# Two DMA queues, an early identity, zero matmuls and VectorE low parts in the front of a clustered-attention and MoE kernel

## The chip, the cores and the metric

The kernel runs on one core of one Trainium2 chip. The metric is the device time of one execution in microseconds; the profile's rows count from the first instruction of the profiled execution.

## The reference

Clustered attention feeds a mixture of experts, and that feeds a dense layer pair, all in float32:

```
q, k, v: (2, 8, 768, 64); centroids: (8, 16, 64)
q_assign, k_assign = argmax over the 16 centroids of the normalised q, k
mask = q_assign == k_assign
scores = where(mask, q @ k.T / 8, -1e9); attn = softmax(scores); x = attn @ v
x: (1536, 512) -> top-1 of 8 experts, relu(x @ w1[e]) @ w2[e], with two gates
-> h = x @ w_in; (h * sigmoid(1.702 h)) @ w_out
```

## The kernel before, in words

The attention is worked in eight pairs of heads (both heads of a pair fill the 128 partitions); a pair has 12 tiles of 128 queries. Each value that goes into a large matmul is split into a high part and a low part (low = x - high). Engines run instruction lists of their own and meet in semaphores.

For each pair n: `load(n)` on SyncE (line 375) fetches q, k and v rows into `qn`, `kn`, `vn`. TensorE turns them in four groups of three 128x128 transposes (`transposed`, 696; the instruction is on line 692). ScalarE copies each group out of PSUM into `x32` (`out_32`, 1031). VectorE casts it into `hi_t` (`high`, 1295) and GpSimd subtracts into `lo_t` (`low`, 555). TensorE multiplies `x32` with the turned centroids `cent_t` (`clusters`, 708, 24 matmuls of 32 columns on line 718). VectorE and GpSimd turn the products into one-hot rows (`cluster_maxima` 1304, `value_clusters` 561, `pick_clusters` 1318). TensorE turns those (`masks`, 722), and ScalarE copies them out into `onehot_t` (`mask_out`, 1045, which raises `t_done`). SyncE copies high, low and one-hot rows within SBUF into the stacks `qa`, `qb`, `ka`, `kb` (`stack`, 386: six row copies a head on line 399, two mask rows a head on 402 and 403). `scores` (731) multiplies the stacks: two matmuls on `qa`, `ka` (738) and, after a wait for the mask rows, two on `qb`, `kb` (742).

Order in the front (pair 0). SyncE: centroids twice (417, 418), `load(0)`, `load(1)`, four loads of the gate weights into `fold` (423, each raising `s_wg` by 16), two fills from `zeros` (425, 426), `stack(0)`, then the loop of later pairs. GpSimd: constants (508 to 537; the identity `ident` is filled at 508 and finished at 524), low parts of pair 0 (570), `value_clusters(0)`, `split_v(0)` (high and low parts of v). VectorE: zeros, the centroids' norms and scaling (1271 to 1285), their copy out of PSUM (1290), `high(0, j)`, the cluster steps of pair 0, the maxima of tiles 0 and 1. ScalarE: a square root for the centroids, four `out_32`, `mask_out(0)`, the exponentials of tile 0.

TensorE waits for all constants (line 694), then:

```
770:             for j in range(4):
771:                 transposed(0, j, None, bank=2 + j)
772:             pe.wait_ge(s_cstep, 7)
773:             tr(ps[:, 7, 0:P], cent[:, :, :].rearrange("p a d -> p (a d)")).then_inc(s_cent_t, 1)
774:             pe.wait_ge(s_cent_ok, 1)
775:             for part in range(3):
776:                 clusters(0, part, None)
777:             masks(0, (c_read, 1))
778:             scores(0, 0, 0, stacks=0)
779:             scores(1, 1, 0)
780:             transposed(1, 0, (t_done, 1))
...
857:             pe.wait_ge(s_wg, 64)
858:             for i in range(PAIRS):
859:                 body(i)
```

The body works tile by tile: transposes of probabilities (`probs_t`), the scores of a later tile, the products with the values, and, at fixed tiles, steps of the next pair. The functions that the change touches:

Of the kernel before, what the change touches and what calls it, by code (L numbers as in the profile page):

```python
# [12 lines left out]
P = 128  # L13
# [14 lines left out]
def clustered_attention_moe_mlp(nc, q, k, v, centroids, w_gate, w_output_gate, w1, w2, w_in, w_out, out):  # L28
# [5 lines left out]
    T = S // P  # L34
# [44 lines left out]
    with ctx:  # L79
# [3 lines left out]
        def sem(name):  # L83
            return ctx.enter_context(nc.semaphore(name))
# [139 lines left out]
        s_const = sem("s_const")  # L224
        s_zero = sem("s_zero")
# [145 lines left out]

        @block.sync
        def _(sp):

            def load(i):

                par, b, hp = i % 2, i // PPB, i % PPB
                if i >= 2:
                    sp.wait_ge(x_ready, (i - 1) * 4)
                    sp.wait_ge(v_done, 2 * (i - 1))  # L380
                for h in range(2):
                    for src, dst, s in ((q_v, qn, s_q), (k_v, kn, s_k)):
                        sp.dma_start(dst[par][:, :, h * D:(h + 1) * D], src[b, 2 * hp + h]).then_inc(s[par], 16)
                sp.dma_start(vn[par][:, :, :], v_v[b, :, 2 * hp:2 * hp + 2]).then_inc(s_v[par], 16)

            def stack(n):

                par = n % 2
                sp.wait_ge(l_done, 4 * n + 4)
                if n >= 2:  # L390
                    sp.wait_ge(s_ready, (n - 1) * TPP)

                def parts(h):
                    rows = slice(h * D, h * D + D)
                    for dst, src in (
                        (qa[par][h][0:D, :], hi_t[0]), (qa[par][h][D:P, :], lo_t[0]), (qb[par][h][0:D, :], hi_t[0]),
                        (ka[par][h][0:D, :], hi_t[1]), (ka[par][h][D:P, :], hi_t[1]), (kb[par][h][0:D, :], lo_t[1]),
                    ):
                        sp.dma_start(dst.bitcast(F32), src[rows, :].bitcast(F32)).then_inc(s_stack[par][h], 16)

                def mask_rows(h):
                    sp.dma_start(qb[par][h][D:D + C, :].bitcast(F32), onehot_t[h * C:h * C + C, :].bitcast(F32)).then_inc(s_mask[par][h], 16)
                    sp.dma_start(kb[par][h][D:D + C, :].bitcast(F32), onehot_t[(2 + h) * C:(3 + h) * C, :].bitcast(F32)).then_inc(s_mask[par][h], 16)

                parts(0)
                if n == 0:

                    sp.wait_ge(t_done, n + 1)
                    mask_rows(0)
                    parts(1)  # L410
                else:
                    parts(1)
                    sp.wait_ge(t_done, n + 1)
                    mask_rows(0)
                mask_rows(1)

            sp.dma_start(cent[:, 0, :], centroids.rearrange("h c d -> (h c) d")).then_inc(s_cent, 16)
            sp.dma_start(cent[:, 1, :], centroids.rearrange("h c d -> (h c) d")).then_inc(s_cent, 16)
            load(0)
            load(1)  # L420
# [6 lines left out]
            stack(0)  # L427
# [79 lines left out]
        def _(pool):  # L507
            last = nc.gpsimd.memset(ident[:], 0.0)
# [15 lines left out]
            nc.gpsimd.affine_select(out=ident[:], in_=ident[:], compare_op=ALU.not_equal, fill=1.0, base=0, pattern=[[-1, P]], channel_multiplier=1).then_inc(s_const, 1)  # L524
            nc.gpsimd.affine_select(out=fold[:, :, 0:D], in_=fold[:, :, 0:D], compare_op=ALU.not_equal, fill=1.0, base=0, pattern=[[0, H], [-1, D]], channel_multiplier=1).then_inc(s_const, 1)
            pool.wait_ge(s_const, 3)
            nc.gpsimd.tensor_copy(ident_b[:], ident[:])
# [27 lines left out]
            def low(n, j):  # L555

                wait_apart(pool, h_done, 4 * n + j + 1)
                cols = slice((j % 2) * GQ, (j % 2 + 1) * GQ)
                nc.gpsimd.tensor_tensor(lo_t[j // 2][:, cols], x32[j // 2][:, cols], hi_t[j // 2][:, cols].bitcast(F32), ALU.subtract).then_inc(l_done, 1)

            def value_clusters(n):

                wait_apart(pool, c_read, n + 1)
                nc.gpsimd.tensor_tensor(
                    cval[:, :, :].rearrange("p t (a c) -> p (t a) c", c=C), ceq[:, :, :].rearrange("p t (a c) -> p (t a) c", c=C),
                    rev[:, :].unsqueeze(1).to_broadcast([P, 4 * T, C]), ALU.mult,
                ).then_inc(c_val, 1)

            for j in range(4):
                low(0, j)  # L570
            value_clusters(0)
# [118 lines left out]
        def _(pe):  # L690
# [3 lines left out]
            pe.wait_ge(s_const, 8)  # L694
# [75 lines left out]
            for j in range(4):  # L770
                transposed(0, j, None, bank=2 + j)
            pe.wait_ge(s_cstep, 7)
            tr(ps[:, 7, 0:P], cent[:, :, :].rearrange("p a d -> p (a d)")).then_inc(s_cent_t, 1)
            pe.wait_ge(s_cent_ok, 1)
            for part in range(3):
                clusters(0, part, None)
            masks(0, (c_read, 1))
            scores(0, 0, 0, stacks=0)
# [247 lines left out]
        def _(act):  # L1026

            act.wait_ge(s_cstep, 1)
# [40 lines left out]
            nc.scalar.activation(warm[:, 0:1], zeros[:, 0:1], ACT.Exp)  # L1069
            mask_out(0)  # L1070
            exps(0, 0, 0)
# [182 lines left out]
        def _(dve):  # L1254
# [37 lines left out]
            dve.wait_ge(s_const, 8)  # L1292
# [60 lines left out]
            for j in range(4):  # L1353
                high(0, j)
            cluster_maxima(0, 0)
            cluster_maxima(0, 1)
# [299 lines left out]
```

## Time and profile before

| | |
|---|---|
| median of 3 runs | 801.15 us (799.76 to 804.41) |
| the profiled execution | 799.89 us, span 798.4 us |
| mean granted TensorE clock | 0.987 |
| TensorE busy | 748.6 us, 94% of the span |
| VectorE, ScalarE, GpSimd busy | 426.7, 371.9, 165.6 us |
| DMA moved | 86.36 MB |

Times are microseconds unless marked ns. PE is TensorE, DVE VectorE, ACT ScalarE, POOL GpSimd; SPq is SyncE's queue, whose rows give the time that issuing a DMA takes. L692 is line 692. In rows of the chain a piece has start, length, what it is, and how many instructions were merged. In rows of the timeline the bracket at the end gives the idle time before the instruction and what ended it. PEclk is the granted clock as a share of 2.4 GHz. A row of windows has the stretch, its length, the busy time (and count) of TensorE, or of PE, PEld, DVE, ACT and POOL, then PEclk, the DMA engines' mean busy share and the GB/s that they moved.

### The profile page before, as it was taken

To read this page: it belongs to the slowest core of one execution; us is meant where nothing else is said; L and a number is where in the kernel's file an instruction comes from. 1 tells how busy PE (TensorE), PEld (TensorE's weight loads), DVE (VectorE), ACT (ScalarE), POOL (GpSimd) and SP (SyncE) were. 2 spreads that over 40 slices of the span, in tenths; PEclk is the share of its full clock that TensorE was granted. 3 is DMA by queue.
4 is the path that set the end of the run, shared out by engine and by line. 5 is a ranking of instruction groups with operands and counts; after the bars stand their busy time and mean duration, and the time that the engine had idled before them with its cause. 6 is when DMAs were issued, how large, how long until landed. Compare 5 with 4: busy or idle time off the path is not lost.

```text
span 798.4 us, 11944 instructions
## 1 busy us (share of the span) xinstructions
PE 748.6 (94%) x4099; PEld 645.2 (81%) x4099; DVE 426.7 (53%) x791; ACT 371.9 (47%) x707; POOL 165.6 (21%) x253
## 2 busy tenths in 40 slices
PE   4799999999999988689999999999999999999994
PEld 3699999998999976567878787878888888888883
DVE  4678888889889856354645565463322221221221
ACT  2577877877778844454746474552111011011010
POOL 5223332332636963100101010100001000020001
PEclk9999999999999999989999999999999999999998
DMA  8684453643627345865464536060000000010001
GB/s 179 153 188 97 92 132 93 154 112 91 178 62 210 114 169 132 245 236 198 135 249 153 203 123 237 14 212 1 1 0 29 25 0 1 1 54 0 1 1 53
DMA packets 61330, 86.36 MB, mean 108 GB/s; under 512 B 32576, under 2 KB 34768, under 8 KB 60752
## 3 DMA queue, kind: packets, MB, share of 16 engines
q1 hardware_dynamic: 55728, 75.23, 33.4%
q0 software_dynamic: 3376, 6.35, 2.3%
q10 hardware_dynamic: 2160, 3.93, 1.8%
q8 instruction: 38, 0.62, 0.3%
q14 instruction: 28, 0.23, 0.1%
HBM read 56.01 MB, written 9.05 MB: 81 GB/s over the span
## 4 chain that ended last, share of the span: by engine, by line
PE 82%; DVE 4%; ACT 3%; issue 3%; DMA 2%; ACTq 2%; POOL 1%; SPq 1%; another core or an unknown queue 0%; DVEq 0%; POOLq 0%
PE ps L980 16%; PE ps L692 11%; PE ps L766 8%; PE ps L995 5%; PE ps L997 5%; PE ps L996 5%; PE ps L742 4%; PE ps L738 4%; PE ps L910 4%; PE ps L912 3%; PE ps L911 3%; PE ps L718 3%; PE ps L897 2%; PE ps L898 2%; PE ps L899 2%
## 5 line engine op out<-in xcount | busy, mean ns | idle before, releaser
L1240 ACT ACTIVATE g<-ps 128x512 f32<-128x512 f32 x48 | 28.7, 598 | 205.4 <-PE ps L980 205.4
L1621 DVE CAST gt_h<-g 128x512 fp32r<-128x512 f32 x48 | 20.5, 427 | 179.7 <-ACT g L1240 179.7
L1365 DVE TENSOR_TENSOR pt_l<-ps,pt_h 128x384 fp32r<-128x384 f32 x192 | 97.9, 551 | 32.5 <-ACT pt_h L1078 31.1
L1078 ACT CAST pt_h<-ps 128x384 fp32r<-128x384 f32 x192 | 84.4, 486 | 31.1 <-PE ps L692 30.9
L1330 DVE TENSOR_REDUCE nmax<-ps 128x1 f32<-128x768 f32 x96 | 90.9, 947 | 6.0 <-PE ps L742 5.9
L1055 ACT ACTIVATE probs<-ps,nmax 128x768 f32<-128x768 f32 x96 | 88.3, 920 | 6.5 <-DVE nmax L1330 6.0
L692 PE MATMUL ps<-ident,probs 128*128 128x128 f32 x576 | 83.2, 276 | 1.6 <-DVE pt_l L1365 0.7
L980 PE MATMUL ps<-x2t_h,wl 128*128 128x512 f32 x192 | 74.9, 390 | 0.3 <-DVE wl L1538 0.3
L995 PE MATMUL ps<-wh,gt_l 128*128 128x512 f32 x192 | 74.8, 390 | 0.0
L980 PE MATMUL ps<-x2t_h,wh 128*128 128x512 f32 x192 | 74.7, 389 | 0.0
L980 PE MATMUL ps<-x2t_l,wh 128*128 128x512 f32 x192 | 74.7, 389 | 0.0
L997 PE MATMUL ps<-wh,gt_h 128*128 128x512 f32 x192 | 74.7, 389 | 0.0
L996 PE MATMUL ps<-wl,gt_h 128*128 128x512 f32 x192 | 74.7, 389 | 0.0
L692 PEld LDWEIGHTS ps<-ident,probs 128*128 128x128 f32 x576 | 66.7, 141 | 9.7 <-DVE pt_l L1365 3.0
L766 PE MATMUL ps<-pt_h,vs 128*128 128x384 f32 x192 | 68.9, 359 | 0.0
L766 PE MATMUL ps<-pt_l,vs 128*128 128x384 f32 x192 | 64.7, 337 | 0.0
L897 PE MATMUL ps<-wh,ht_l 128*128 128x512 f32 x128 | 54.4, 425 | 8.6 <-issue 5.1
L910 PE MATMUL ps<-wh,xt_l 128*128 128x512 f32 x128 | 53.9, 421 | 6.9 <-DVE xt_l L1484 6.8
L738 PE MATMUL ps<-ka,qa 128*128 128x384 f32 x192 | 58.1, 384 | 1.2 <-DMA kb<-lo_t 1.2
L1538 DVE TENSOR_TENSOR wl<-raw,wh 128x1024 fp32r<-128x1024 f32 x36 | 42.6, 1221 | 25.6 <-ACT wh L1151 25.6
L1533 DVE TENSOR_TENSOR wl<-raw,wh 128x1024 fp32r<-128x1024 f32 x36 | 42.6, 1221 | 24.5 <-ACT wh L1146 24.4
L681 POOL DMA_INDIRECT out<-zeros,row_token x3 | 3.0, 995 | 245.1 <-ACT zeros L1250 157.5
(198 smaller groups left out, 1504.1 us busy)
## 6 DMA issues: line engine op xcount, KB each, us to landing
raw<-in_moe_w SPq DMA_DIRECT2D x32, 1024.0 KB, 7.9
ka<-hi_t SPq DMA_DIRECT2D x32, 192.0 KB
raw<-in_moe_w_in SPq DMA_DIRECT2D x4, 1024.0 KB, 6.9
raw<-in_moe_w_out SPq DMA_DIRECT2D x4, 1024.0 KB, 6.7
xg<-xs ACTq DMA_DIRECT2D x15, 256.0 KB
qn<-in_q SPq DMA_DIRECT2D x16, 192.0 KB, 3.7
kn<-in_k SPq DMA_DIRECT2D x16, 192.0 KB, 3.9
vn<-in_v SPq DMA_DIRECT2D x8, 384.0 KB, 5.2
```

The source lines that it names most:

```text
L692: return nc.tensor.transpose(dst, src, ident[0:src.shape[0], :] if src.shape[0] < P else ident[:, :])
L738: nc.tensor.matmul(ps[:, bank + half, 0:GQ], qa[par][h][:, rows], ka[par][h][:, half * GQ:(half + 1) * GQ], start=True, stop=False)
L766: last = nc.tensor.matmul(ps[:, 6, 0:GQ], vs[par][:, h * T + c, :], src[gp][:, c, :], start=(c == 0 and src is pt_h), stop=(c == T - 1 and ...
L910: nc.tensor.matmul(ps[:, half, :], xt_l[:, c, :], wh[slot][:, w], start=(c == 0), stop=False)
L980: last = nc.tensor.matmul(ps[:, f % 2, :], a[c // 2][:, w], b[:, c, cols], start=first, stop=(c == DC - 1 and a is wh and b is x2t_h))
L995: nc.tensor.matmul(ps[:, 4 + j, :], gt_l[f % 2][:, tok], wh[slot][:, w], start=(f == 0), stop=False)
L996: nc.tensor.matmul(ps[:, 4 + j, :], gt_h[f % 2][:, tok], wl[slot][:, w], start=False, stop=False)
L997: last = nc.tensor.matmul(ps[:, 4 + j, :], gt_h[f % 2][:, tok], wh[slot][:, w], start=False, stop=(f == FC2 - 1))
L1055: nc.scalar.activation(probs[s % 2][:, :].rearrange("p (a n) -> p a n", a=2), halves(score_bank(s)), ACT.Exp, bias=nmax[:, s % 4:s % 4 + 1 ...
L1078: nc.scalar.copy(pt_h[g % 2][:, half * GT:(half + 1) * GT, t3 * P:(t3 + 1) * P], ps[:, 4 + half, 0:GQ].rearrange("p (c n) -> p c n", c=GT) ...
L1330: nc.vector.reduce_max(nmax[:, s % 4:s % 4 + 1], halves(score_bank(s)), AX.XY, negate=True).then_inc(m_ready, 1)
L1365: nc.vector.tensor_tensor(pt_l[g % 2][at_p], ps[:, 4 + half, 0:GQ].rearrange("p (c n) -> p c n", c=GT), pt_h[g % 2][at_p].bitcast(F32), AL ...
```

## The change

In the front, SyncE loads only q (pair 0, half of the centroids, pair 1) and ScalarE's queue takes the other half of the centroids and the k loads. The stack copies of pair 0 are divided in the same way, the q rows on SyncE and the k rows on ScalarE. The loads of v for pairs 0 and 1, the gate weights and the two fills stand on SyncE behind the stack of pair 0. GpSimd makes the identity first, with a semaphore of its own. TensorE waits for the identity alone in place of all constants, turns the centroids between q and k, and multiplies zeros at four places (3, 1, 5 and 3 matmuls of 128 x 256, into PSUM bank 6). VectorE makes the low parts of pair 0 and its cluster values, which GpSimd did. Later pairs keep the order of their steps. The diff, cut:

```diff
--- before.py
+++ after.py
...
+        def load_heads(eng, view, bufs, signals, i):
+            par, b, hp = i % 2, i // PPB, i % PPB
+            for h in range(2):
+                eng.dma_start(bufs[par][:, :, h * D:(h + 1) * D], view[b, 2 * hp + h]).then_inc(signals[par], 16)
+        def query_rows(eng, n, h):
+            par, rows = n % 2, slice(h * D, h * D + D)
+            for dst, src in ((qa[par][h][0:D, :], hi_t[0]), (qa[par][h][D:P, :], lo_t[0]), (qb[par][h][0:D, :], hi_t[0])):
+                eng.dma_start(dst.bitcast(F32), src[rows, :].bitcast(F32)).then_inc(s_stack[par][h], 16)
+        def key_rows(eng, n, h):
+            par, rows = n % 2, slice(h * D, h * D + D)
+            for dst, src in ((ka[par][h][0:D, :], hi_t[1]), (ka[par][h][D:P, :], hi_t[1]), (kb[par][h][0:D, :], lo_t[1])):
+                eng.dma_start(dst.bitcast(F32), src[rows, :].bitcast(F32)).then_inc(s_stack[par][h], 16)
+        def query_mask(eng, n, h):
+            par = n % 2
+            eng.dma_start(qb[par][h][D:D + C, :].bitcast(F32), onehot_t[h * C:h * C + C, :].bitcast(F32)).then_inc(s_mask[par][h], 16)
+        def key_mask(eng, n, h):
+            par = n % 2
+            eng.dma_start(kb[par][h][D:D + C, :].bitcast(F32), onehot_t[(2 + h) * C:(3 + h) * C, :].bitcast(F32)).then_inc(s_mask[par][h], 16)
         @block.sync
         def _(sp):
+            def load_values(i):
+                par, b, hp = i % 2, i // PPB, i % PPB
+                sp.dma_start(vn[par][:, :, :], v_v[b, :, 2 * hp:2 * hp + 2]).then_inc(s_v[par], 16)
             def load(i):
-                par, b, hp = i % 2, i // PPB, i % PPB
-                if i >= 2:
-                    sp.wait_ge(x_ready, (i - 1) * 4)
-                    sp.wait_ge(v_done, 2 * (i - 1))
-                for h in range(2):
-                    for src, dst, s in ((q_v, qn, s_q), (k_v, kn, s_k)):
-                        sp.dma_start(dst[par][:, :, h * D:(h + 1) * D], src[b, 2 * hp + h]).then_inc(s[par], 16)
-                sp.dma_start(vn[par][:, :, :], v_v[b, :, 2 * hp:2 * hp + 2]).then_inc(s_v[par], 16)
+                sp.wait_ge(x_ready, (i - 1) * 4)
+                sp.wait_ge(v_done, 2 * (i - 1))
+                load_heads(sp, q_v, qn, s_q, i)
+                load_heads(sp, k_v, kn, s_k, i)
+                load_values(i)
             def stack(n):
-                par = n % 2
                 sp.wait_ge(l_done, 4 * n + 4)
                 if n >= 2:
                     sp.wait_ge(s_ready, (n - 1) * TPP)
-                def parts(h):
-                    rows = slice(h * D, h * D + D)
-                    for dst, src in (
-                        (qa[par][h][0:D, :], hi_t[0]), (qa[par][h][D:P, :], lo_t[0]), (qb[par][h][0:D, :], hi_t[0]),
-                        (ka[par][h][0:D, :], hi_t[1]), (ka[par][h][D:P, :], hi_t[1]), (kb[par][h][0:D, :], lo_t[1]),
-                    ):
-                        sp.dma_start(dst.bitcast(F32), src[rows, :].bitcast(F32)).then_inc(s_stack[par][h], 16)
-                def mask_rows(h):
-                    sp.dma_start(qb[par][h][D:D + C, :].bitcast(F32), onehot_t[h * C:h * C + C, :].bitcast(F32)).then_inc(s_mask[par][h], 16)
-                    sp.dma_start(kb[par][h][D:D + C, :].bitcast(F32), onehot_t[(2 + h) * C:(3 + h) * C, :].bitcast(F32)).then_inc(s_mask[par][h], 16)
-                parts(0)
-                if n == 0:
-                    sp.wait_ge(t_done, n + 1)
-                    mask_rows(0)
-                    parts(1)
-                else:
-                    parts(1)
-                    sp.wait_ge(t_done, n + 1)
-                    mask_rows(0)
-                mask_rows(1)
+                for h in range(2):
+                    query_rows(sp, n, h)
+                    key_rows(sp, n, h)
+                sp.wait_ge(t_done, n + 1)
+                for h in range(2):
+                    query_mask(sp, n, h)
+                    key_mask(sp, n, h)
+            load_heads(sp, q_v, qn, s_q, 0)
             sp.dma_start(cent[:, 0, :], centroids.rearrange("h c d -> (h c) d")).then_inc(s_cent, 16)
-            sp.dma_start(cent[:, 1, :], centroids.rearrange("h c d -> (h c) d")).then_inc(s_cent, 16)
-            load(0)
-            load(1)
+            load_heads(sp, q_v, qn, s_q, 1)
+            sp.wait_ge(l_done, 4)
+            query_rows(sp, 0, 0)
+            sp.wait_ge(t_done, 1)
+            query_mask(sp, 0, 0)
+            query_rows(sp, 0, 1)
+            query_mask(sp, 0, 1)
+            load_values(0)
+            load_values(1)
             for half in range(2):
                 for n, w in enumerate((w_gate, w_output_gate)):
                     sp.dma_start(fold[half * D:(half + 1) * D, :, D + n * E:D + (n + 1) * E], w.rearrange("(h d) e -> d h e", d=D)).then_inc(s_wg, 16)
             sp.wait_ge(s_zero, 1)
             sp.dma_start(xs[E * REGION:E * REGION + TILE, :], zeros[:, :]).then_inc(s_fill, 16)
             sp.dma_start(row_info.rearrange("(p r) c -> p (r c)", p=P), zeros[:, 0:2 * (E * REGION + TILE) // P]).then_inc(s_fill, 16)
-            stack(0)
             for i in range(PAIRS - 1):
                 if i + 2 < PAIRS:
                     load(i + 2)
@@ -505,7 +525,9 @@
         @block.gpsimd
         def _(pool):
-            last = nc.gpsimd.memset(ident[:], 0.0)
+            nc.gpsimd.memset(ident[:], 0.0).then_inc(s_ident, 1)
+            pool.wait_ge(s_ident, 1)
+            nc.gpsimd.affine_select(out=ident[:], in_=ident[:], compare_op=ALU.not_equal, fill=1.0, base=0, pattern=[[-1, P]], channel_multiplier=1).then_inc(s_ident, 1)
             nc.gpsimd.memset(fold[:, :, 0:D], 0.0)
             nc.gpsimd.memset(before[:], 1.0)
             nc.gpsimd.memset(ones[:], 1.0)
@@ -521,10 +543,10 @@
             nc.gpsimd.memset(gap_b[:, :, :], 0.0)
             nc.gpsimd.iota(ibuf[:, 1, 0:NTHR], pattern=[[TILE, NTHR]], base=0, channel_multiplier=0).then_inc(s_const, 1)
             pool.wait_ge(s_const, 1)
-            nc.gpsimd.affine_select(out=ident[:], in_=ident[:], compare_op=ALU.not_equal, fill=1.0, base=0, pattern=[[-1, P]], channel_multiplier=1).then_inc(s_const, 1)
             nc.gpsimd.affine_select(out=fold[:, :, 0:D], in_=fold[:, :, 0:D], compare_op=ALU.not_equal, fill=1.0, base=0, pattern=[[0, H], [-1, D]], channel_multiplier=1).then_inc(s_const, 1)
-            pool.wait_ge(s_const, 3)
-            nc.gpsimd.tensor_copy(ident_b[:], ident[:])
+            pool.wait_ge(s_const, 2)
+            pool.wait_ge(s_ident, 2)
+            nc.gpsimd.tensor_copy(ident_b[:], ident[:]).then_inc(s_const, 1)
             nc.gpsimd.affine_select(out=fold[:, :, 0:D], in_=fold[:, :, 0:D], compare_op=ALU.not_equal, fill=1.0, base=-D, pattern=[[0, H], [-1, D]], channel_multiplier=1).then_inc(s_const, 1)
             nc.gpsimd.affine_select(out=before[:], in_=before[:], compare_op=ALU.is_gt, fill=0.0, base=0, pattern=[[1, P]], channel_multiplier=-1).then_inc(s_const, 1)
@@ -566,9 +588,6 @@
                     rev[:, :].unsqueeze(1).to_broadcast([P, 4 * T, C]), ALU.mult,
                 ).then_inc(c_val, 1)
-            for j in range(4):
-                low(0, j)
-            value_clusters(0)
             split_v(0)
             def sums(g):
@@ -691,7 +710,10 @@
             def tr(dst, src):
                 return nc.tensor.transpose(dst, src, ident[0:src.shape[0], :] if src.shape[0] < P else ident[:, :])
-            pe.wait_ge(s_const, 8)
+            def idle(n):
+                for _ in range(n):
+                    nc.tensor.matmul(ps[:, 6, 0:2 * P], zeros[:, 0:P], zeros[:, 0:2 * P], start=True, stop=True)
             def transposed(n, j, free, bank=7):
@@ -767,14 +789,22 @@
                 if part == GT - 1:
                     last.then_inc(pv_done, 1)
-            for j in range(4):
+            pe.wait_ge(s_zero, 1)
+            idle(3)
+            pe.wait_ge(s_ident, 2)
+            for j in range(2):
                 transposed(0, j, None, bank=2 + j)
             pe.wait_ge(s_cstep, 7)
             tr(ps[:, 7, 0:P], cent[:, :, :].rearrange("p a d -> p (a d)")).then_inc(s_cent_t, 1)
+            for j in range(2, 4):
+                transposed(0, j, None, bank=2 + j)
+            idle(1)
             pe.wait_ge(s_cent_ok, 1)
             for part in range(3):
                 clusters(0, part, None)
+            idle(5)
             masks(0, (c_read, 1))
+            idle(3)
             scores(0, 0, 0, stacks=0)
             scores(1, 1, 0)
             transposed(1, 0, (t_done, 1))
@@ -1025,6 +1055,9 @@
         @block.scalar
         def _(act):
+            act.dma_start(cent[:, 1, :], centroids.rearrange("h c d -> (h c) d")).then_inc(s_cent, 16)
+            for n in range(2):
+                load_heads(act, k_v, kn, s_k, n)
             act.wait_ge(s_cstep, 1)
             nc.scalar.activation(cents[:, 1:2], cents[:, 0:1], ACT.Sqrt).then_inc(s_cstep, 1)
@@ -1067,7 +1100,13 @@
                 out_32(0, j, True, bank=2 + j)
             act.wait_ge(s_zero, 1)
             nc.scalar.activation(warm[:, 0:1], zeros[:, 0:1], ACT.Exp)
+            act.wait_ge(l_done, 4)
+            key_rows(act, 0, 0)
             mask_out(0)
+            act.wait_ge(t_done, 1)
+            key_mask(act, 0, 0)
+            key_rows(act, 0, 1)
+            key_mask(act, 0, 1)
             exps(0, 0, 0)
             def probs_high(tile, half):
@@ -1289,7 +1328,6 @@
                 src = ps[rows, 7, 0:P].rearrange("p (a h c) -> p a h c", h=2, c=C)[:, :, h, :]
                 last = nc.vector.tensor_copy(cent_t[rows, :, cols], src)
             last.then_inc(s_cent_ok, 1)
-            dve.wait_ge(s_const, 8)
             C0 = 1
             def high(n, j):
@@ -1352,7 +1390,16 @@
             for j in range(4):
                 high(0, j)
+                dve.wait_ge(h_done, j + 1)
+                cols = slice((j % 2) * GQ, (j % 2 + 1) * GQ)
+                nc.vector.tensor_tensor(lo_t[j // 2][:, cols], x32[j // 2][:, cols], hi_t[j // 2][:, cols].bitcast(F32), ALU.subtract).then_inc(l_done, 1)
             cluster_maxima(0, 0)
+            dve.wait_ge(c_read, 1)
+            dve.wait_ge(s_const, 8)
+            nc.vector.tensor_tensor(
+                cval[:, :, :].rearrange("p t (a c) -> p (t a) c", c=C), ceq[:, :, :].rearrange("p t (a c) -> p (t a) c", c=C),
+                rev[:, :].unsqueeze(1).to_broadcast([P, 4 * T, C]), ALU.mult,
+            ).then_inc(c_val, 1)
             cluster_maxima(0, 1)
             pick_clusters(0)
             maxima(0, 0)
```

## Rows read from the trace of the kernel before

**Rows 1.** Part 4 of the page: the chain that ended last, shares by engine

```profile
PE 82%; DVE 4%; ACT 3%; issue 3%; DMA 2%; ACTq 2%; POOL 1%; SPq 1%; another core or an unknown queue 0%; DVEq 0%; POOLq 0%
```

**Rows 2.** The chain in order of time, 0 to 70 us: start, length, what

```profile
3.42 3.76 DMA qn<-in_q
...
7.32 3.02 PE ps L692 x13
...
10.87 5.34 PE ps L718 x24
...
17.54 1.00 POOL cval L564
...
23.14 2.12 DMA kb<-onehot_t
...
28.48 0.87 PE ps L692 x3
...
30.50 0.98 PE ps L692 x9
...
38.51 1.71 PE ps L718 x16
...
50.96 0.63 PE ps L753 x6
```

**Rows 3.** Timeline, 0 to 6 us: the loads and the centroids' chain

```profile
1.09 0.39 SPq L417 DMA_DIRECT2D cent<-in_centroids  x1
...
2.00 0.70 SPq L383 DMA_DIRECT2D qn<-in_q  x1
...
3.62 0.17 DVE L1271 MEMSET cent_t<- 128x128 f32 x1 [1.54 <-DMA cent<-in_centroids]
...
5.49 0.29 DVE L1285 TENSOR_SCALAR cent<-cent,cents 128x128 f32<-128x128 f32 x1
```

**Rows 4.** Windows, TensorE: length, PE busy (instructions), PEclk, DMA share, GB/s

```profile
11.80:12.80 1.00, 1.00 (x6) 1.00 1.07 302
...
338.00:340.00 2.00, 0.00 (x0) 1.00 0.98 353
...
342.00:344.00 2.00, 1.00 (x3) 0.50 1.07 423
...
348.00:350.00 2.00, 2.00 (x12) 1.00 0.54 160
```

**Rows 5.** Part 5 of the page, groups of instructions: VectorE's low parts of weights

```profile
L1533 DVE TENSOR_TENSOR wl<-raw,wh 128x1024 fp32r<-128x1024 f32 x36 | 42.6, 1221 | 24.5 <-ACT wh L1146 24.4
```

**Rows 6.** Timeline, 10 to 50 us: VectorE and GpSimd

```profile
10.85 2.80 DVE L1302 CAST hi_t<-x 128x384 fp32r<-128x384 f32 x4
...
11.37 4.09 POOL L559 TENSOR_TENSOR lo_t<-x,hi_t 128x384 fp32r<-128x384 f32 x4 [5.24 <-DVE hi_t L1302]
...
19.87 0.88 DVE L1326 TENSOR_SCALAR onehot<-onehot 128x192 bf16<-128x192 bf16 x1
...
48.65 0.21 DVE L1326 TENSOR_SCALAR onehot<-onehot 128x192 bf16<-128x192 bf16 x1
```

**Rows 7.** Timeline, 12 to 22 us: SyncE's issues, the masks and their copy

```profile
12.07 0.64 SPq L423 DMA_DIRECT2D fold<-in_moe_w_output_gate  x1
...
15.49 0.53 SPq L399 DMA_DIRECT2D qa<-hi_t  x1
...
20.85 0.82 PE L728 MATMUL ps<-ident_b,onehot 128*64 128x128 bf16 x6 [4.65 <-DVE onehot L1326]
...
21.71 0.79 ACT L1051 CAST onehot_t<-ps 64x768 fp32r<-64x768 bf16 x1 [9.56 <-PE ps L728]
```

**Rows 8.** Windows 25 to 30; landing of line 423; GB/s in 40 slices, 7 to 15

```profile
25.00:30.00 5.00, 4.45 (x15) 3.98 (x16) 2.01 (x3) 2.02 (x5) 0.00 (x0) 1.00 0.99 213
...
DMA to landing us min/median/max: 3.3/3.7/4.5
...
GB/s 227 282 271 371 399 370 310 301 287 274 246 241 232 220 216 220 218 216 216 218 216 232 211 255 264 269 300 338 338 252 140 76 59 40 42 331 317 297 325 309
```

More of the change, by code:

```diff
@@ L224, in clustered_attention_moe_mlp @@
         s_const = sem("s_const")
+        s_ident = sem("s_ident")
         s_zero = sem("s_zero")
```

## The prediction

> **What bounds the kernel now.** I read the shares of the chain of waits first, then the chain in order of time over the first 40 us, then the timeline of the same stretch. The chain lies on TensorE for 82% of the span [rows 1]: from the first pair's loop on, whatever delays TensorE delays the end. The change touches only what comes before that loop, and a few steps inside it not at all, so the quantity to forecast is one instant: B, when TensorE starts the loop body. Before, B is 28.48 us, the first transposes of probabilities [rows 2]. The chain ahead of it is: loads of queries until 7.18, 13 transposes at 7.32, 24 cluster matmuls from 10.87 to 16.22, a chain of small cluster operations with one on GpSimd (17.54), the mask copies whose last lands at 25.27, scores, maximum, exponentials [rows 2]. At the end every microsecond of B is a microsecond of time, with one correction for TensorE's pace, below.
>
> The profiled execution took 799.89 us at a span of 798.4, so 1.5 us lie around the span; it is 1.3 us under the median of the runs, 801.15, and I make the sum against 799.89.
>
> **Part 1, the loads and the centroids.** The old SyncE order is centroids twice, then q and k in turn; the first q load is issued at 2.00 and the centroids at 1.09, and the centroids' chain, which starts when they land at 3.62, ends with the scaling at 5.49 (0.29 long, so 5.78): 2.16 us from landing to ready [rows 3]. New: the two q loads of pair 0 go first on SyncE and k goes on ScalarE's queue. The first q load moves from 2.00 to about 1.09, 0.9 us, and there is one load less between the two q's, so q can land at about 6.2 where it was 7.18. But half of the centroids (SyncE's) is now third, issued at about 2.5, and moves behind 384 KB of queries. Bounds for its landing: as before, 2.5 us after issue (1.09 to 3.6), so 5.0; or right behind q, 6.5. I take 6.5, since 64 KB of centroids and the first loads share the engines. Then centroids are ready at 8.7, and TensorE, which has done the q transposes by 7.7, waits for them ahead of the k transposes. Centroid transpose 0.4, six k transposes 1.5 at the pace of before (13 in 3.02 us [rows 2]), ScalarE's copy 0.6, and one zero matmul beside it: the clusters start at about 11.2 (bounds 10.0 to 11.6), before 10.87. The first part gives nothing back: +0.3. Identity made first costs and gains nothing on the path: it is ready well before the loads in either order. ScalarE's own five issues, 0.65 each like SyncE's, end at about 4.4, and its table load, 1.3, is over before the centroids' chain asks for the square root at 7; hidden by the loads.
>
> **Part 2, the zero matmuls.** TensorE ran at half pace through all of the front: the 24 cluster matmuls took 5.34 us, 222 ns each, and 16 of the same took 1.71 us later, 107 ns each [rows 2]. The granted clock reads 1.00 there all the same [rows 4], so for this stretch the pace of the matmuls has to say it. They ran for 8.9 us nearly without a stop (7.32 to 16.22) and never came to the full pace, 2.4 GHz. The change puts three zero matmuls at about 1.8. Their price is not in the trace; the nearest full-precision rows are 32 columns (107 ns) and 80 columns (line 753), six in 0.63 us, 105 ns each at full pace [rows 2]. By columns from the second, 256 columns are an estimated 0.34 us, 0.67 at half pace; if that row hides overlap it is 0.45 and 0.9. Three last 2 to 2.7 us, end by 4.5, and the array idles until q lands at 6.2. What 8.9 us of work did not do, I don't expect of these. So the clusters stay at half pace, 11.2 to 16.5. After them come five zeros, 3.4 to 4.5 us, in the shadow of the cluster chain, and they should bring the full pace for the masks and scores.
>
> **Part 3, low parts and cluster values on VectorE.** GpSimd took 4.09 us for four lows, the last ending at 15.46, and the first copies were issued at 15.49 [rows 6, 7]. On VectorE a low of 384 columns costs, from the row of 1024 columns at 1221 ns [rows 5], 0.46 us, with the cast 0.36 to 0.7 before it (2.80 us for four [rows 6]): four pairs take 3.5 us from 9.5, held up by the last copy at 11.1, to 13.0. The stack copies start 2.5 us earlier and from two queues. They are 1.18 MB, which at 213 GB/s, the rate of these copies while all 16 DMA engines are busy [rows 8], take 5.5 us. With about 1.1 us from an issue to its first bytes and 0.8 from the last byte to the waiter (my split of the 2.12 us that a small mask transfer takes [rows 2], with nothing and all of it as bounds) they have landed at about 20.4. The cluster chain loses the GpSimd step (1.00 to 0.46) and, since GpSimd no longer splits the values beside it, the last operation falls from 0.88 to the 0.21 that it has in pair 1 [rows 6]. The chain of before, from 16.22 to the masks' start at 20.85 [rows 7], or 4.6 us, shrinks to about 3.1, so at 19.6 the masks could start; the five zeros may hold TensorE until 20.5 (bounds 19.9 to 21.0). Masks 0.6, ScalarE's copy 0.8 [rows 7]: T, the time at which the one-hot rows are out of PSUM, is about 21.7 (before 22.50). Mask rows from two queues save one issue, 0.6: landed T+2.2, where it was T+2.8. From T to the body it was 6.0 us (22.50 to 28.48); with mask rows 0.6 earlier and two scores matmuls at full pace, 0.4, the body could start at about T+5.0 = 26.7, 1.8 us earlier than now. That is the gain that one reads off the diff.
>
> **Part 4, what was moved behind.** On SyncE the values of pairs 0 and 1 and the four gate loads into the fold matrix no longer stand in the idle stretch (issued by 12.07, [rows 7]) but behind the wait for T. And TensorE waits for all four gate loads (line 857) before the body. From T SyncE issues: mask rows 0.6, three row copies 1.9, mask rows 0.6, two value loads 1.4, four gate loads 2.7. The last gate load is issued at T+6.6. From there to landing such a load took 3.3 to 4.5 us [rows 8]: B cannot be before T+9.9. By bytes: both queues' rows, 1.2 MB from T+1.8 on (the first is issued at T+0.65) at 213 GB/s, are through at T+7.4; 786 KB of values at 300 to 370 GB/s [rows 8] at T+9.7; the gate loads, 8-element pieces, moved at 40 to 76 GB/s for about 1 us [rows 8], at T+10.7; and the same 0.8 for completion. So B = T+11.5 by bytes, T+10.7 by the median landing. I take T+11.3 = 33.0, since the rows show the engines full. That is +4.5 against 28.48. The values land first, GpSimd has split them by about T+12.5, and their first reader is the body's fourth tile, 6 us or more behind B: hidden.
>
> The Trainium skill, DMA: Bandwidth & Descriptors, in the section Issuing engines are not separate DMA queues, says that transfers started from several engines share the same 16 DMA engines and only issue time is saved. By that B is the T+11.5 of the bytes, not the T+10.7 of the latencies; the full DMA share of the copies in this trace agrees.
>
> **The pace at the restart.** TensorE would be done with scores and the first transposes of pair 1 by about T+4 and idle for 7 us. The trace shows what follows: no matmul in 338 to 340, and the granted clock is 0.50 in 342 to 344 and 1.00 again by 348 to 350 [rows 4]. Before, it worked from 25.3 (the mask rows' landing) and came to full pace at about 30.2: three transposes 0.87 at 28.48, nine 0.98 at 30.50 [rows 2]. That is 4.9 us at half pace, 1.7 of them behind B. New, all 4.9 lie behind B; 3.2 more us at half pace lose half of it: +1.6 (bounds 0.5, as VectorE limits these steps too, and 2.5).
>
> **Sum.** +4.5 +1.6 = +6.1: 799.9 + 6.1 = 806.0 us. With T between 20.3 and 22.5, the gate loads between T+9.9 and T+13 and the pace term, +2.2 to +9.5.
>
> **Rivals.**
> A, clusters at full pace: the zeros do raise the clock, they start at 10.2, are done by 13.0, and the lows on VectorE end at 13.2. T is 17.6. The rows of head 0 then still fill the queues until 19.8, head 1's until 25.4, values 27.7, gate loads 28.7: B 29.5. +1.0 +1.5 = 802.4. For it: the zeros are there; against it: 8.9 us of work at half pace. Chance 0.18.
> B, the gate loads are small and pass the bulk: they land 2.1 us after issue like the mask rows, B = T+8.7 = 30.4, +1.9 +1.6: 803.4. Against it: their own landings of 3.3 and more. Chance 0.11.
> C, faster: the centroids land at 4.6 and the clusters start at 8.4 at full pace, T is 15.6. The issue bound then is T+9.9 = 25.5; the bytes say 27.5. It is decided by B: under about 25.4 with the body warm (another 0.9) it passes 4 us. 796 to 798. It needs three things of which the trace shows none. Chance 0.07.
> That the changed order leaves the gate loads' wait harmless could only be if B without it, T+5, came later than the loads; nothing in the rows comes near.
>
> **Chances.** A measurement of this kernel tells about 0.5%, 4 us, from no change. The forecast case has 0.64, of which 0.05 end within 4 us. A puts 0.04 and B 0.03 beyond it. Slower 0.66, same 0.27, faster 0.07. The range takes the forecast's own bounds and reaches down past A and B, 800.8 to 810.0; it leaves out C and the tail above.
>
> **What would show it.** In the profile after: an idle stretch of TensorE of some 6 us or more before the first transposes of probabilities, at about 33, ended by the fold matrix's loads; the cluster matmuls at 5.3 us in all, starting near 11; the centroids landing behind the queries; lows on VectorE done by 13; mask rows landed 2.2 us behind the copy out. It is wrong if the body starts before 29, if the clusters take 2.6 us, or if the body starts late but the total does not follow.

## The result and the profile after

The changed kernel took 809.03 us (median of 6, 807.1 to 812.1) against 801.58 for the kernel before in the same runs: a ratio of 1.0094, with an interval of 1.0062 to 1.0126. The forecast was 806.0 with a range of 800.8 to 810.0, so slower was right and the size 3 us short. The profiled execution took 807.1 us at a span of 805.6.

Part 1 and the clock row of part 2 of the page after:

```profile
PE 756.3 (94%) x4123; PEld 650.9 (81%) x4123; DVE 427.0 (53%) x796; ACT 371.2 (46%) x707; POOL 160.3 (20%) x248
...
PEclk7799999999999999899999999999999999999997
```

The chain in order of time from the copy of the one-hot rows to the body answers to [rows 2] and [rows 7]; the columns are start, length, what:

```profile
21.97 0.80 ACT onehot_t L1084
...
22.79 0.58 SPq L394
...
23.41 0.59 SPq L383
...
24.68 1.20 SPq L383
...
25.92 1.90 SPq L394
...
27.86 1.89 SPq L408
...
30.34 0.68 SPq L444
...
32.42 2.67 DMA fold<-in_moe_w_output_gate
...
35.14 0.90 PE ps L711 x3
```

Below, T is the time at which the one-hot rows are out of PSUM, here 22.77 (21.97 and 0.80). The whole stretch from 22.8 to 35.1 lies on SyncE's queue: mask rows, row copies, mask rows, values, gate loads (L444), then the landing of the last gate load. TensorE starts the body at 35.14; before it was 28.48 [rows 2]. The waits of the same kernel, 0 to 42 us (who waited for whom: total, times, longest):

```profile
PE ps L711 <- DMA fold<-in_moe_w_output_gate: 7.9, 1, 7.9
...
ACT pt_h L1117 <- PE ps L711: 5.8, 1, 5.8
```

The start of the front, from the timeline, answers to [rows 3, 6]:

```profile
1.80 2.93 PE L716 MATMUL ps<-zeros 128*128 128x256 f32 x6 [1.80 <-DVE zeros L1294]
...
6.85 0.85 PE L711 MATMUL ps<-ident,qn 128*128 128x128 f32 x6 [2.12 <-DMA qn<-in_q]
7.12 0.17 DVE L1310 MEMSET cent_t<- 128x128 f32 x1 [5.04 <-DMA cent<-in_centroids]
...
9.28 1.49 PE L711 MATMUL ps<-ident,kn 128*128 128x128 f32 x6
...
11.43 5.30 PE L740 MATMUL ps<-cent_t,x 128*128 128x32 f32 x24
...
12.99 0.56 DVE L1395 TENSOR_TENSOR lo_t<-x,hi_t 128x384 fp32r<-128x384 f32 x1
...
16.54 4.61 PE L716 MATMUL ps<-zeros 128*128 128x256 f32 x10
...
21.08 0.85 PE L750 MATMUL ps<-ident_b,onehot 128*64 128x128 bf16 x6
```

The six q transposes ran at full pace, 0.85 us, and the six k transposes two microseconds later at half pace, 1.49. Between them TensorE waited for the centroids, and the granted clock fell to half, the lower of its two levels (1.2 in place of 2.4 GHz); it fell again before the body. Windows of the kernel after (length, TensorE busy, PEclk, DMA share, GB/s):

```profile
7.00:8.00 1.00, 0.70 (x6) 1.00 1.34 223
8.00:9.00 1.00, 0.00 (x0) 0.65 1.34 218
9.00:10.00 1.00, 0.99 (x5) 0.50 0.88 140
...
30.00:31.00 1.00, 0.00 (x0) 0.50 0.86 195
...
38.00:39.00 1.00, 1.00 (x7) 0.50 0.99 225
39.00:40.00 1.00, 1.00 (x9) 0.99 1.16 261
```

The loss is all in the front. The first matmul of the values product, in the body's fourth tile, starts at 36.28 before and 43.88 after, 7.6 us later; the two profiled executions differ by 7.2. From there to the end they take 762.1 and 761.7 us (span less that start).

### The profile page after: what moved, and what is told of

The parts are those of the page before. It is cut to its first block, busy times and chain, and to the rows that moved or that the text cites. A ratio compares the mean times of both kernels' runs of the same rounds, so it can differ in the third digit from the quotient of the medians.

```text
span 805.6 us, 11988 instructions
## 1 busy us (share of the span) xinstructions
PE 756.3 (94%) x4123; PEld 650.9 (81%) x4123; DVE 427.0 (53%) x796; ACT 371.2 (46%) x707; POOL 160.3 (20%) x248
## 4 chain that ended last, share of the span: by engine, by line
PE 81%; DVE 4%; ACT 3%; issue 3%; DMA 3%; ACTq 2%; SPq 2%; POOL 1%; another core or an unknown queue 0%; DVEq 0%; POOLq 0%
PE ps L1010 16%; PE ps L711 11%; PE ps L788 8%; PE ps L1025 5%; PE ps L1026 5%; PE ps L1027 5%; PE ps L764 4%; PE ps L760 4%; PE ps L940 4%; PE ps L942 3%; PE ps L941 3%; PE ps L740 3%; PE ps L927 2%; PE ps L929 2%; PE ps L928 2%
## 5 line engine op out<-in xcount | busy, mean ns | idle before, releaser
L1279 ACT ACTIVATE g<-ps 128x512 f32<-128x512 f32 x48 | 28.7, 598 | 205.4 <-PE ps L1010 205.4
L1668 DVE CAST gt_h<-g 128x512 fp32r<-128x512 f32 x48 | 20.5, 428 | 179.9 <-ACT g L1279 179.9
L940 PE MATMUL ps<-wh,xt_l 128*128 128x512 f32 x128 | 54.5, 426 | 10.9 <-DVE xt_l L1531 10.7
L764 PE MATMUL ps<-kb,qb 80*128 80x384 f32 x192 | 50.0, 341 | 1.8 <-DMA kb<-onehot_t 1.8
```

The source lines that it names most:

```text
L940: nc.tensor.matmul(ps[:, half, :], xt_l[:, c, :], wh[slot][:, w], start=(c == 0), stop=False)
```

## The experiments

The kernel before was timed again beside each group: its median was 802.27 beside e1 to e4, 801.01 beside e5 to e8 and 801.99 beside e9 and e10. The ratio is to that, and it, more than the median, compares kernels of different groups. B is the start of the body and V that of the first values product; they and the span are those of one profiled execution for each kernel.

| kernel | median us | ratio (95%) | B | V | span |
|---|---|---|---|---|---|
| before | 801.6 | 1 | 28.48 | 36.28 | 798.4 |
| after | 809.0 | 1.0094 (1.0062 to 1.0126) | 35.14 | 43.88 | 805.6 |
| e1, gate loads early | 802.6 | 1.0009 (0.9994 to 1.0024) | 27.32 | 36.87 | 797.3 |
| e2, gate loads and values early | 802.4 | 1.0004 (0.9989 to 1.0019) | 29.91 | 39.15 | 798.6 |
| e3, before with gate loads late | 807.5 | 1.0072 (1.0058 to 1.0086) | 34.52 | 43.30 | 807.0 |
| e4, no zeros | 807.8 | 1.0069 (1.0053 to 1.0086) | 34.68 | 43.70 | 807.5 |
| e5, e2 and zeros ahead of the body | 800.1 | 0.9976 (0.9957 to 0.9995) | 29.20 | 36.48 | 800.7 |
| e6, e2 with ScalarE's queue relieved | 799.7 | 0.9979 (0.9964 to 0.9993) | 28.71 | 35.98 | 796.1 |
| e7, e6 with centroids first | 796.6 | 0.9933 (0.9908 to 0.9959) | 24.13 | 32.63 | 797.8 |
| e8, e7 with more zeros | 795.2 | 0.9912 (0.9896 to 0.9928) | 24.58 | 31.83 | 794.0 |
| e9, before with zeros alone | 799.7 | 0.9976 (0.9961 to 0.9991) | 26.32 | 33.95 | 798.5 |
| e10, before with VectorE's lows alone | 800.1 | 0.9978 (0.9965 to 0.9991) | 27.37 | 36.09 | 798.8 |

One profile tells little of a median. From V to the end, where all kernels do the same work, the profiled executions took between 759.5 us (e2) and 765.2 (e7). What makes these 5.7 us isn't known, so a gain of 2 or 3 us is read from the medians, and B and V show only where it can come from.

**e1: the gate loads back into the idle stretch.**

```diff
             load_heads(sp, q_v, qn, s_q, 1)
+            for half in range(2):
+                for n, w in enumerate((w_gate, w_output_gate)):
+                    sp.dma_start(fold[half * D:(half + 1) * D, :, D + n * E:D + (n + 1) * E], ...
             sp.wait_ge(l_done, 4)
...
             load_values(1)
-            for half in range(2):
-                for n, w in enumerate((w_gate, w_output_gate)):
-                    sp.dma_start(fold[half * D:(half + 1) * D, :, D + n * E:D + (n + 1) * E], ...
```

> The changed kernel with one move: SyncE issues the four gate loads right behind the q loads of pair 1, in place of behind the loads of v. Theory (TensorE's body waits for the gate loads): that wait goes, TensorE's idle stretch before the first transposes of probabilities shrinks from 7.9 us to about 3, and B moves from 35.1 to about 30. What is late next is ScalarE, whose DMA issues end at 28.9 and hold its first exponential; so the front does not come down to T+5. Total 800.5 to 802.5, that is 6 to 8 us less than the changed kernel. Rival (the clock: TensorE loses by its restart at half pace after any long pause): B moves but the body still starts at half pace, total 803 or more. Rival (the wait only looks like the cause, bulk of the queues is): B stays above 33 and the total above 806.

Measured 802.61, ratio 1.0009: 6.4 us less than the changed kernel, and 0.1 above the range that was expected. The wait for the gate loads is gone, and the body starts at 27.32, behind the first exponential:

```profile
24.23 1.90 ACTq L399 DMA_DIRECT2D kb<-onehot_t  x1
24.50 0.84 PE L711 MATMUL ps<-ident,qn 128*128 128x128 f32 x3
27.32 0.87 PE L711 MATMUL ps<-ident,probs 128*128 128x128 f32 x3 [1.98 <-ACT probs L1088]
```

This settles the main question: the place of four small loads makes 6 of the 7.5 us. B is lower than expected because T is, 20.02; B is T+7.3, as in e2. In this execution the clusters came to full pace halfway, 3.40 us for the 24, though its q transposes, behind the same three zeros, ran at half pace. Its body, in turn, ran at half pace until 33.7, so V is 36.87 and no better than before. With the loads back, the rest of the change together gives nothing.

**e2: the values too.**

```diff
             load_heads(sp, q_v, qn, s_q, 1)
+            load_values(0)
+            load_values(1)
+            for half in range(2):
...
             sp.wait_ge(l_done, 4)
```

> The changed kernel with the loads of v of pairs 0 and 1 and the gate loads issued behind the q loads of pair 1. Theory: the DMA engines idle from about 10 to 14 us in the changed kernel, so 0.8 MB of values fit there for nothing; B as in e1, near 30, since ScalarE's issues bind, and the total within 1 us of e1's. Rival (the bulk of values in the queues slows the row copies and ScalarE's issues): B is 1 us or more under e1's. Rival (values early hold up k or the rows): T moves later than 22.8 by 1 us or more.

Measured 802.41, as e1. With the gate loads early, the values' place cost nothing. In its profile ScalarE's issues run to 28.7 and B is 29.91, as expected.

**e3: the loss put into the kernel before.**

```diff
             load(1)
-            for half in range(2):
...
             stack(0)
+            for half in range(2):
...
```

> The kernel before with one move: SyncE issues the four gate loads behind the stack of pair 0. Theory: this alone makes the loss. Its stack issues end at 30.05, the gate loads at 32.7, landing 2.7 to 4.5 later: B 35.4 to 37.2 against 28.5, restart at half pace another 1, total 807 to 810. Rival (the loss comes from something else in the change): total within 2 us of 801.5.

Measured 807.53, ratio 1.0072: the move alone, in a kernel that has none of the other parts, costs 5.3 us by the medians (before: 802.27). B is 34.52, a little earlier than expected, since the loads landed 2.35 behind the last issue. The chain of e3 has the same shape as that of the changed kernel:

```profile
31.45 0.64 SPq L427
32.12 2.35 DMA fold<-in_moe_w_output_gate
34.52 0.90 PE ps L692 x3
```

**e4: no zero matmuls.** The four `idle` calls and the wait for the zeros are taken out of the changed kernel, nothing else.

> The changed kernel without its zero matmuls. Theory (gate loads bind): the masks no longer wait behind five zeros, T is 1.0 earlier (21.8) and B with it (34.1 or a little more), total 0.5 to 1.5 less than the changed kernel, since the body starts at half pace either way. Rival (the zeros cost the time): total near 802. Rival (the zeros give time that the late loads hide): total 1 or more above the changed kernel.

Measured 807.80 and 1.0069 against 1.0094; the intervals overlap, so no cost or gain of the zeros is shown under the late loads. In the changed kernel the one-hot rows were ready at 19.93 and the masks began at 21.08, 1.15 us later, behind the five zeros. In e4 they began as soon as the rows were ready, at 20.55, on clusters that had started half a microsecond later; B is 34.68 for 35.14.

**e5: the pause before the body filled.**

```diff
             transposed(1, 0, (t_done, 1))
+            idle(6)
```

> e2 with six more zero matmuls behind the first transposes of pair 1, where TensorE waited 2.8 us for the first exponential and its clock fell. Theory (the restart at half pace is a term of its own): six zeros at 0.44 us fill the wait, B stays at 29.9, the granted clock reads 1.00 through the body's first tiles, and from B to the first product with values it takes 8.0 us where e2 took 9.4; total 1 to 2 us less than e2 (800.4 to 801.4). Rival (VectorE and ScalarE limit the first tiles, the pace is worth nothing): same total as e2 within 0.5. Rival (zeros run at half pace and hold the body): B at 31 or later, total above e2's.

Measured 800.12, ratio 0.9976, 2.3 us less than e2 (by the ratios 2.2, with intervals that just overlap). The body's first transposes took 0.52 in place of 0.87, and from B to V it took 7.3 us where e2 took 9.2. Windows of TensorE in e5 and, in the second fence, e2:

```profile
28.00:30.00 2.00, 1.79 (x11) 1.00 0.99 228
30.00:32.00 2.00, 1.81 (x15) 1.00 0.77 228
```

```profile
29.00:30.00 1.00, 0.09 (x1) 0.50 1.01 212
30.00:31.00 1.00, 1.00 (x5) 0.50 0.95 282
...
35.00:36.00 1.00, 1.00 (x8) 0.75 1.18 245
36.00:37.00 1.00, 1.00 (x9) 1.00 0.88 322
```

So the restart at half pace is a term of its own, here 2.0 us in the profile (7.28 against 9.24).

**e6: head 1's key rows back on SyncE.**

```diff
 SyncE:   query_mask(sp, 0, 1)
+SyncE:   key_rows(sp, 0, 1)
+SyncE:   key_mask(sp, 0, 1)
 ScalarE: key_mask(act, 0, 0)
-ScalarE: key_rows(act, 0, 1)
-ScalarE: key_mask(act, 0, 1)
```

> e2 with head 1's key rows and key mask rows issued on SyncE behind the query's, in place of on ScalarE. Theory (in e2 ScalarE's issues, which end at 28.7 under full queues, hold the first exponential): the exponential starts at once behind the first maximum, about 27.3, B is 28.3 in place of 29.9, total 1.5 to 2.5 us less than e2 (800 to 801). Rival (the exponential waits for something else): B stays near 29.9.

Measured 799.74, ratio 0.9979, 2.7 less than e2 (by the ratios 2.0, and again the intervals just overlap). The first exponential starts at 27.57, right behind the first maximum, and B is T+5.6. The gain has a second part that the expectation didn't name: the pause before the body is 1.14 us where e2 had 2.84, and the body starts at full pace, so V comes 3.2 earlier for a B that is 1.2 earlier:

```profile
28.71 0.52 PE L713 MATMUL ps<-ident,probs 128*128 128x128 f32 x3 [1.14 <-ACT probs L1090]
```

In the changed kernel the exponential waited for the last DMA issue:

```profile
26.23 1.82 DVE L1368 TENSOR_REDUCE nmax<-ps 128x1 f32<-128x768 f32 x2 [6.30 <-PE ps L764]
...
26.97 1.91 ACTq L399 DMA_DIRECT2D kb<-onehot_t  x1
...
28.93 0.90 ACT L1088 ACTIVATE probs<-ps,nmax 128x768 f32<-128x768 f32 x1 [6.17 <-DVE nmax L1368]
```

The profile names VectorE's maximum as the releaser, but the maximum of tile 0 was ready near 27.2; what ended last was ScalarE's own issue, at 28.88.

**e7: the centroids ahead of the queries.** SyncE's `cent` load goes ahead of `load_heads(sp, q_v, qn, s_q, 0)` in e6.

> e6 with SyncE's half of the centroids issued ahead of the queries of pair 0. Theory (the centroids behind the queries hold TensorE 1.3 us at 8 to 9 us): they are ready at 6 and no longer bind; q lands 0.4 later; the k transposes wait for k only, which lands at about 7.6; clusters start 0.5 to 0.8 earlier than 11.4, B and total with them, 0.5 to 0.8 less than e6. Rival (k lands so late that nothing moves): no difference.

Measured 796.63, ratio 0.9933: 3.1 less than e6 where 0.5 to 0.8 were expected. The clusters started at 10.44 for 11.74, 1.3 earlier, and in this execution they ran at full pace throughout, 2.87 us. That this is owed to the pause that is gone is likely and not shown: the kernels before and e3 have no such pause either, and their clusters took 5.33. The expectation counted the wait alone; how often the clusters are fast, and how much of the 3.1 us that makes, stays open. The profile can't tell: its V is 3.35 earlier than e6's, and its span 1.7 longer.

**e8: the zeros where the pauses are.**

```diff
             pe.wait_ge(s_zero, 1)
-            idle(3)
+            idle(7)
...
-            idle(5)
+            idle(4)
             masks(0, (c_read, 1))
-            idle(3)
+            idle(6)
...
             transposed(1, 0, (t_done, 1))
+            idle(4)
```

> e7 with 7, 1, 4 and 6 zero matmuls in place of 3, 1, 5 and 3, and 4 more before the body. In the changed kernel the clock rose with the three zeros and fell again in the two pauses before the clusters. Theory: seven zeros fill TensorE until the queries land, with centroids first there is no second pause, the clusters take 2.6 us in place of 5.3, T is near 18 and B near 23.5, the body at full pace: total 793 to 796. Rival (the clusters can't hold the clock): the clusters still take 5.3 and the total is 799 or more. Rival (copies bind): T early but the rows of head 0 land at 19.5, B 23 or later all the same, which the theory includes.

Measured 795.22, ratio 0.9912: 6 us less than the kernel before, 14 less than the changed one, and inside the 793 to 796 that was expected. Against e7 the intervals overlap, so what the added zeros give on top of e7 is not shown. Its timeline shows transposes, clusters and body all at full pace:

```profile
1.81 5.78 PE L718 MATMUL ps<-zeros 128*128 128x256 f32 x14 [1.81 <-DVE zeros L1295]
...
7.43 0.82 PE L713 MATMUL ps<-ident,qn 128*128 128x128 f32 x6
...
9.73 2.84 PE L742 MATMUL ps<-cent_t,x 128*128 128x32 f32 x24 [0.28 <-ACT x L1079]
...
24.58 0.49 PE L713 MATMUL ps<-ident,probs 128*128 128x128 f32 x3
```

It is not free of cost: six zeros behind the masks started just before the clock fell (0.56 in 17 to 18, 0.50 in 18 to 20) and took 4.54 us, so the scores began at 20.92, where e7's had begun at 20.11.

**e9 and e10: two parts alone on the kernel before.** e9 has the zeros (7, 1, 4, 3), e10 has pair 0's low parts and cluster values on VectorE as in the change.

> The kernel before with zero matmuls alone: 7 at first, 1 ahead of the clusters, 4 behind them, 3 behind the masks. Theory (zeros hold the full pace where nothing pauses TensorE for long): clusters 2.7 us shorter, but the stack copies, issued by 19.8 and landed by 22.9 as now, keep the first scores where they are, so T and the masks gain 2.7 and B about 1.5 to 2.5; the body runs at full pace, another 1. Total 2.5 to 3.5 less than the kernel before (797.5 to 798.5). Rival (zeros alone give all that e8 gives): 5 us or more less. Rival (they only help beside the other parts): within 1 us of the kernel before.

> The kernel before with pair 0's low parts and cluster values on VectorE alone. Theory: the cluster values take 0.56 for 1.00 and the last one-hot step 0.21 for 0.88, since GpSimd has split the values long before; T is 1.3 earlier, B and total 1.0 to 1.5 less than the kernel before (about 799.5 to 800). Rival (VectorE's lows delay the clusters' reading): no gain or a loss.

e9: 799.72, ratio 0.9976, 2.3 less than the kernel before, a little under the 2.5 to 3.5 expected. Its clusters took 2.84, but the first scores still waited for the stack copies until 22.62, and the clock had fallen to half by 24 to 26, so the body started at half pace. e10: 800.13, ratio 0.9978, 1.9 less than the kernel before, a little more than expected. In its profile the steps are the forecast ones, 0.56 for the cluster values and 0.21 for the last one-hot step; the clusters there took 2.87 without a single zero, behind transposes at half pace that are the same as in the kernel before, where the clusters took 5.34 [rows 2]:

```profile
7.19 1.51 PE L689 MATMUL ps<-ident,qn 128*128 128x128 f32 x6 [7.19 <-DMA qn<-in_q]
8.50 1.48 PE L689 MATMUL ps<-ident,kn 128*128 128x128 f32 x6
9.78 0.42 PE L689 MATMUL ps<-ident,cent 128*128 128x128 f32 x1
10.74 2.87 PE L715 MATMUL ps<-cent_t,x 128*128 128x32 f32 x24 [0.55 <-DVE cent_t L1287]
...
17.63 0.56 DVE L1318 TENSOR_TENSOR onehot<-cval,cmax 128x384 bf16<-128x384 f32 x1
18.22 0.21 DVE L1323 TENSOR_SCALAR onehot<-onehot 128x192 bf16<-128x192 bf16 x1
```

So e10's early B has two causes, and its part of the median that is the clock's stays open.

## Why the prediction was right, and what was mis-sized

**Part 4, the gate loads' wait: right, and the loss.** It was named with its line and its place, ended TensorE's longest pause (7.9 us, forecast 7), and e1 and e3 prove it from both sides. Its size was short. T was 22.77 where 21.7 was forecast, and B came T+12.4 where T+11.3 was. The failing term is "the last gate load is issued at T+6.6": it was issued at T+9.65. The step took every issue at 0.6 to 0.7 us as in a queue with room. With 1.2 MB queued from two sides, single issues on SyncE took 1.2, 1.9 and 1.89 us. From the last issue to the landing it was then only 2.67, under the 3.3 that I took as the least, so 2.0 of the 3.05 us by which the issue came late were given back at the landing: that B missed by only 2.1 is in part luck. The sum by bytes, T+11.5, came nearer to the measured T+12.4 than the sum by latencies, T+10.7 (with the median landing of 3.7 it should have been T+10.3, further off still). By the rule of the Trainium skill (DMA: Bandwidth & Descriptors, Issuing engines are not separate DMA queues), which stood behind the bytes, transfers from both queues share the engines; the trace agrees, with a DMA share of 0.86 to 1.13 in each microsecond from 25 to 35. The 0.9 us that the bytes still lack, no run takes apart.

**Part 1, loads and centroids: right.** Queries landed at 6.8 (6.2 forecast), the centroids behind them at 7.04 (6.5), ready at 8.97 (8.7), clusters from 11.43 (11.2). Not seen was that the clock falls in the same pause (0.65 in 8 to 9, 0.50 from 9); e7, without the pause, gained more than the wait.

**Part 2, the zeros: half wrong.** The step "what 8.9 us of work did not do, I don't expect of these" failed: after three zeros, 2.93 us of them, the q transposes ran at full pace. The conclusion held by luck: the clock fell while TensorE waited for the centroids, and the clusters took 5.30. A zero matmul took 0.85 to 0.98 us at half pace and about 0.45 at full pace where my estimates were 0.67 to 0.9 and 0.34 to 0.45. The five behind the clusters held the masks until 21.08, not 20.5, the larger half of T's error; another 0.2 is in the forecast itself, since its 20.5, 0.6 and 0.8 make 21.9 and not 21.7. Rival A was nearer than its chance of 0.18 says: e1 ran half of its clusters at full pace with the very zeros of the change.

**Part 3, VectorE's lows and the cluster chain: right.** A low took 0.56, not 0.46; the last ended at 13.55, forecast 13.0. The cluster chain took 3.2 us (16.76 to 19.93), forecast 3.1. The mask rows landed at T+2.8 (TensorE went on at 25.57) and not at T+2.2: the issue that two queues save gave nothing. What the step left out is ScalarE: its DMA issues stand ahead of its first exponential and hold it until 28.9, 1.6 us late: from T to B it took 7.3 in e2 and 5.6 in e6. Under the gate loads this cost nothing, but the "gain that one reads off the diff", a body at T+5, was not there to be had with the ScalarE queue as it is: e2, without the late loads, starts at 29.91, T+7.3.

**The restart: right in kind, smaller.** The forecast term was 1.6 (0.5 to 2.5). V moved by 7.60 and B by 6.66, so it cost 0.94. The clock read 0.50 from 29 until 39, 4 us into the body.

**Sum.** B +6.66 for +4.5, restart +0.94 for +1.6: +7.6 at V, +7.2 at the end, +7.5 in the medians, for the forecast +6.1. The mechanism was right. B is 2.1 over: T +1.1, the last issue +3.05, its landing -2.0. The restart, 0.7 under, took back a part of that too.

## What to carry to other kernels

A load that is small and needed late is safe in an idle stretch of the queue and dangerous behind bulk: when issues are moved, list who waits for each one, not only for the one that the move is meant to speed up. In a front that waits, price an issue by whether the queue is full (0.6 us with room, 1.9 without, on the issuing engine's own time line), and keep the issues off the engine that has the next step to do. A pause of TensorE can cost twice, by its length and by the half pace behind it. Zeros alone on the kernel before gave 2.3 us; the changed kernel with the gate loads and values early, ScalarE's queue relieved and the centroids first came out 4.4 us under the kernel before (e7), and 5.8 with more zeros (e8).

## What the runs showed of the hardware that was not expected

The 24 cluster matmuls of 32 columns took 5.3 us in the kernels before, after, e2, e3, e4, e5 and e6, 3.40 in e1, and 2.84 to 2.87 in e7, e8, e9 and e10. Before, e3 and e10 run the same work on TensorE up to there, 13 transposes in 3.0 us and no zeros, and still differ: 5.3, 5.3 and 2.87. So the pace can differ with the same work ahead of it, and a single profile does not tell a kernel's own pace. Single executions of e7 lie between 792.3 and 801.4; how much of that is this pace isn't shown, since the stretch from V to the end varies by 5.7 us among the profiles as well.

Products of zeros can raise the clock. Without them the six q transposes took 1.51 us in all four profiles (before, e3, e4, e10); behind seven zeros 0.82 in both (e8, e9); behind three zeros 0.84 or 0.85 in three (after, e2, e6) and 1.51 in the other three (e1, e5, e7). And the granted clock reads 1.00 at the start of each profile until its first fall, though the k transposes of e5 took 1.49 us under such a reading; for that stretch only the durations tell the pace.
